# Second MLP with gate and value by Strassen's scheme on blocks of 768 tokens

## The edit

Two chunks and 768 tokens now form a 2 x 2 block problem for each of gate and value: the 512 input features are two halves of 256, the two chunks are the rows, two groups of 384 tokens the columns. Strassen's scheme (Winograd's form) computes the four results from seven block products instead of eight, with four sums of weight blocks (GpSimd, per pair of chunks), four sums of token blocks (GpSimd, per block of tokens), and sums of the products, partly in PSUM and partly by copies to SBUF (ScalarE, `snapshot`) and additions (VectorE, `combine`).

There are three blocks of 768 tokens with six pairs of chunks each. The weights no longer stay in SBUF: each of the 18 pairs loads its gate, value and output weights, sums them and splits them anew. The output products of a pair come during the next pair, three tiles after its fourth step and three after its fifth; each tile sums only over one pair in PSUM, and VectorE adds it to `yacc` in SBUF (`y_sum`). The sum of squares moves from VectorE (one reduction) to GpSimd (three additions). All loops of the second MLP are unrolled.

Left out of the diff below are the tiles' and semaphores' declarations, the norm, the placing of the first block's work inside the first MLP, and the old `second_mlp` of ScalarE and VectorE.

```diff
...
+    TH = 384
+    TB2 = 2 * TH
     NB2 = T // TB2
     C2 = F2 // P
-    LAG2 = 2
+    PB = C2 // 2
+    NP = NB2 * PB
     YT = TB2 // P
-    PIECE = KT * P
-    Q1, Q2 = 2 * C1, 3 * C2
+    WST = 14 * P
+    A11, A12, A21, A22, S2, S3, S4 = (2 * P * i for i in range(7))
+    S1 = A21
+    STEPS = (("X", A11, True), ("Z", A12, True), ("Y", S3, True), ("X", S2, False), ("X", S1, False),
+             ("X", S4, False), ("Y", A22, False))
+    NS = len(STEPS)
...
+        snap = sb("snap", [P, 3, 2, TH], f32, part2)
+        g2f = sb("g2f", [P, 2, TB2], f32, part2)
+        yacc = sb("yacc", [P, YT, DM], f32, part2)
...
+        up_b = {"X": banks[4:6], "Z": banks[6:8], "Y": banks[0:2]}
+        y_b = banks[2:4]
...
+        def t_source(j):
+            if j in (0, 1, 5):
+                k, s = ((0, 0), (1, 0), None, None, None, (1, 1))[j]
+                return xn[:, 2 * k:2 * k + 2, s * TH:(s + 1) * TH]
+            return tf[:, (2, 1, 0, 0, 3)[j - 2], :].rearrange("p (t s) -> p t s", t=2)
...
+            def load_pair(n):
+                c0 = 2 * (n % PB)
+                if n == 0:
+                    sp.wait_ge(s_h, C1 * (NB1 - 1) + 4 + BEGUN)
+                    sp.wait_ge(s_g_used, C1 * (NB1 - 1) + 3 + BEGUN)
+                elif n == 1:
+                    sp.wait_ge(s_g_used, C1 * NB1 + BEGUN)
+                else:
+                    sp.wait_ge(s_up, 2 * NS * (n - 1))
+                for m, src in enumerate((w_gate, w_val)):
+                    for c in range(2):
+                        sp.dma_start(wst_raw[n % 2][:, m, 1, PIECE * c:PIECE * (c + 1)]
+                                     .rearrange("p (t f) -> p t f", t=KT),
+                                     src.rearrange("(t p) f -> p t f", p=P)[:, :, (c0 + c) * P:(c0 + c + 1) * P]
+                                     ).then_inc(s_wst_in[n % 2][m], 16)
+            def load_out(n):
+                c0 = 2 * (n % PB)
+                if n == 0:
+                    sp.wait_ge(s_g_used, C1 * NB1 + BEGUN)
+                else:
+                    sp.wait_ge(s_y, YT * n)
+                for c in range(2):
+                    sp.dma_start(wo_raw[:, c, 1, :], w_out[(c0 + c) * P:(c0 + c + 1) * P, :]).then_inc(s_wo_in, 16)
...
+            for n in range(NP):
+                i, p = n // PB, n % PB
+                if n + 1 < NP:
+                    load_pair(n + 1)
+                if p == 0 and i + 1 < NB2:
+                    load_block2(i + 1)
+                if p == 0 and i > 0:
+                    store_block2(i - 1)
+                load_out(n)
             store_block2(NB2 - 1)
...
+            def weight_sums(n):
+                for m in range(2):
+                    own = wst_raw[n % 2][:, m, 1, :]
+                    part = [own[:, at:at + 2 * P] for at in (A11, A12, A21, A22, S2, S3, S4)]
+                    a11, a12, a21, a22, s2, s3, s4 = part
+                    at = 3 * (2 * n + m)
+                    pool.wait_ge(s_wst_in[n % 2][m], 32 * (n // 2 + 1))
+                    pool.tensor_tensor(s3, a11, a21, ALU.subtract).then_inc(s_wst_part, 1)
+                    pool.wait_ge(s_wst_part, at + 1)
+                    pool.tensor_tensor(a21, a21, a22, ALU.add).then_inc(s_wst_part, 1)
+                    pool.wait_ge(s_wst_part, at + 2)
+                    pool.tensor_tensor(s2, a21, a11, ALU.subtract).then_inc(s_wst_part, 1)
+                    pool.wait_ge(s_wst_part, at + 3)
+                    pool.tensor_tensor(s4, a12, s2, ALU.subtract).then_inc(s_wst_sum, 1)
+            def weight_lo(n):
+                pool.wait_ge(s_wst_hi, 2 * n + 2)
+                pool.tensor_tensor(wst[n % 2][:, 1, 1, :], wst_raw[n % 2][:, 1, 1, :],
+                                   wst[n % 2][:, 1, 0, :].bitcast(f32), ALU.subtract).then_inc(s_wst_lo[1], 1)
...
+            square_sums(0)
+            weight_sums(0)
+            token_sums(0)
+            weight_lo(0)
+            for n in range(NP):
+                i, p = n // PB, n % PB
+                if n + 1 < NP:
+                    weight_sums(n + 1)
+                    weight_lo(n + 1)
+                if i + 1 < NB2 and p == 0:
+                    square_sums(i + 1)
+                if i + 1 < NB2 and p == 4:
+                    token_sums(i + 1)
...
+            def weight_hi(n, m):
+                act.wait_ge(s_wst_sum, 2 * n + m + 1)
+                act.activation(wst[n % 2][:, m, 0, :], wst_raw[n % 2][:, m, 1, :], ACT.Copy).then_inc(s_wst_hi, 1)
+            def out_hi(n):
+                act.wait_ge(s_wo_in, 32 * (n + 1))
+                act.activation(wo[:, :, 0, :], wo_raw[:, :, 1, :], ACT.Copy).then_inc(s_wo_hi, 1)
+            def snapshot(n, which, k, m):
+                act.wait_ge(s_up, up_done(n, k, m))
+                if n > 0:
+                    if m == 0:
+                        act.wait_ge(s_c, 6 * (n - 1) + (1, 3, 5)[which])
                     else:
-                        act.wait_ge(s_y_tile, (YT - 1) * i + t + 1)
-                    act.activation(ysb[:, t, :], y_b[t][:, :], ACT.Copy).then_inc(s_y_act, 1)
+                        act.wait_ge(s_g2, 4 * (n - 1) + (1, 2, 4)[which])
+                act.activation(snap[:, which, m, :], up_b["XYX"[which]][m][:, 0:TH], ACT.Copy).then_inc(s_snap, 1)
+            def silu_of(n, which):
+                own = g2f[:, which // 2, which % 2 * TH:(which % 2 + 1) * TH]
+                if which == 1:
+                    act.wait_ge(s_up, up_done(n, 5, 0))
+                    if n > 0:
+                        act.wait_ge(s_g2lo, 2 * n - 1)
+                    act.activation(own, up_b["X"][0][:, 0:TH], ACT.Silu).then_inc(s_silu, 1)
+                else:
+                    act.wait_ge(s_c, 6 * n + (1, 0, 5, 3)[which])
+                    act.activation(own, own, ACT.Silu).then_inc(s_silu, 1)
+            def g_hi(n, c):
+                act.wait_ge(s_g2, 4 * n + 3 + c)
+                if n > 0:
+                    act.wait_ge(s_y, YT * n)
+                act.activation(g2[:, c, 0, :], g2f[:, c, :], ACT.Copy).then_inc(s_g2hi, 1)
+            def pair_end(n):
+                silu_of(n, 2)
+                g_hi(n, 0)
+                out_hi(n)
+                g_hi(n, 1)
+            def pair(n):
+                i, p = n // PB, n % PB
+                later_block, more = p == PB - 1 and i + 1 < NB2, n + 1 < NP
+                if n > 0:
+                    pair_end(n - 1)
+                if p == 0 and i > 0:
+                    token_hi(i, 5)
+                    token_hi(i, 6)
+                if p == 1 and i + 1 < NB2:
+                    norm_hi(i + 1)
+                snapshot(n, 0, 0, 0)
+                snapshot(n, 0, 0, 1)
+                silu_of(n, 0)
+                if later_block:
+                    token_hi(i + 1, 0)
+                    token_hi(i + 1, 1)
+                snapshot(n, 1, 2, 0)
+                snapshot(n, 1, 2, 1)
+                if later_block:
+                    token_hi(i + 1, 2)
+                snapshot(n, 2, 3, 0)
+                snapshot(n, 2, 3, 1)
+                if later_block:
+                    token_hi(i + 1, 3)
+                if more:
+                    weight_hi(n + 1, 0)
+                    weight_hi(n + 1, 1)
+                if p == 0 and i + 1 < NB2:
+                    norm(i + 1)
+                if p == 1 and i + 1 < NB2:
+                    norm_root(i + 1)
+                silu_of(n, 3)
+                if later_block:
+                    token_hi(i + 1, 4)
+                silu_of(n, 1)
...
+            def token_lo(i, j):
+                dve.wait_ge(s_thi, NS * i + j + 1)
+                dve.tensor_tensor(t_slot(j, 1), t_source(j), t_slot(j, 0).bitcast(f32), ALU.subtract
+                                  ).then_inc(s_tlo, 1)
+            def weight_lo(n):
+                dve.wait_ge(s_wst_hi, 2 * n + 1)
+                dve.tensor_tensor(wst[n % 2][:, 0, 1, :], wst_raw[n % 2][:, 0, 1, :],
+                                  wst[n % 2][:, 0, 0, :].bitcast(f32), ALU.subtract).then_inc(s_wst_lo[0], 1)
+            def out_lo(n):
+                dve.wait_ge(s_wo_hi, n + 1)
+                dve.tensor_tensor(wo[:, :, 1, :], wo_raw[:, :, 1, :], wo[:, :, 0, :].bitcast(f32), ALU.subtract
+                                  ).then_inc(s_wo_lo, 1)
+            def combine(n, which):
+                k, kind, c = ((1, "Z", 0), (4, "X", 3), (6, "Y", 2))[which]
+                for m in range(2):
+                    dve.wait_ge(s_up, up_done(n, k, m))
+                    dve.wait_ge(s_snap, 6 * n + 2 * which + m + 1)
+                    held = snap[:, which, m, :]
+                    if m == 0:
+                        if n > 0:
+                            dve.wait_ge(s_g2lo, 2 * n - 1 + c // 2)
+                        dst = g2f[:, c // 2, c % 2 * TH:(c % 2 + 1) * TH]
+                    else:
+                        dst = held
```

(197 more changed lines are left out.)

352 lines of the change are left out of this document (130 added, 222 removed).

## What the kernel has to compute

```python
# attention: q, k, v are (4, 8, 576, 64); a local part (|i - j| < 4) plus a part on means of 4 positions
x = attention.transpose(0, 2, 1, 3).reshape(2304, 512)
# first MLP, w_in 512 x 2048, w_out 2048 x 512
h = x @ w_in
x = (np.maximum(h, 0.0) + alpha * np.minimum(h, 0.0)) @ w_out
# second MLP, w_gate and w_val 512 x 1536, w_out 1536 x 512
rms = np.sqrt(np.mean(x * x, axis=-1, keepdims=True) + 1e-06)
xn = x / rms * rms_g
g = xn @ w_gate
silu = g * (1.0 / (1.0 + np.exp(-g)))
val = xn @ w_val
return (silu * val) @ w_out
```

## Where the time went without the edit

| | before |
|---|---|
| median of 3 runs | 1011.8 us (1010.08 to 1012.62) |
| profiled execution, span | 1007.8 us |
| TensorE matmuls busy (instructions) | 986.0 us, 98% (7207) |
| TensorE weight loads busy | 941.7 us, 93% |
| VectorE busy | 528.3 us, 52% |
| ScalarE busy | 407.0 us, 40% |
| GpSimd busy | 113.4 us, 11% |
| TensorE's share of the chain that ended last | 88% |
| share of `up2`'s matmuls, of `down2`'s, in that chain | 30%, 15% |
| DMA traffic | 52.19 MB |

### Profiler output for the unedited kernel

How to read it: one execution, slowest core, us unless ns; L and a number is a source line. 1 busy time by engine, 2 the same in 40 slices (tenths; PEclk the granted TensorE clock), 3 DMA queues, 4 the chain that set the end, 5 groups by cost and what they waited for, 6 DMA issues and landing times.

```text
span 1007.8 us, 19333 instructions
## 1 busy us (share of the span) xinstructions
PE 986.0 (98%) x7207; PEld 941.7 (93%) x7207; DVE 528.3 (52%) x961; ACT 407.0 (40%) x960; POOL 113.4 (11%) x122
## 2 busy tenths in 40 slices
PE   8899999999999999999999999999999999999998
PEld 7888999998999999999999999999999999999997
DVE  6887875765766758667456455234234234234211
ACT  6656544444444444444456344223223223223211
POOL 4665300002100012000011221000000000000000
PEclk9999999999999999999999999999999999999999
DMA  8931311013201032010154400100100100000000
GB/s 166 270 92 37 95 37 45 25 43 84 49 19 47 12 101 60 20 49 2 39 187 147 128 1 28 36 1 27 36 0 29 34 0 31 31 0 31 1 1 31
DMA packets 98801, 52.19 MB, mean 52 GB/s; under 512 B 60565, under 2 KB 92841, under 8 KB 98729
## 3 DMA queue, kind: packets, MB, share of 16 engines
q1 hardware_dynamic: 94584, 50.14, 17.8%
q10 hardware_dynamic: 4144, 1.03, 0.7%
HBM read 41.72 MB, written 9.44 MB: 51 GB/s over the span
## 4 chain that ended last, share of the span: by engine, by line
PE 88%; DVE 7%; issue 3%; ACT 2%; DVEq 0%; POOL 0%; POOLq 0%; ACTq 0%
PE banks L1266 30%; PE banks L1193 18%; PE banks L1179 17%; PE banks L1281 15%; PE banks L1160 2%; DVE pos L968 1%; PE banks L1144 1%; PE banks L1136 1%; PE banks L1122 1%; PE banks L1131 1%; PE banks L1165 1%; PE banks L1148 1%; ACT W_front L658 0%; PE banks L1229 0%; DVE g1lo L975 0%
## 5 line engine op out<-in xcount | busy, mean ns | idle before, releaser
L1266 PE MATMUL banks<-xnhi,W_front 128*128 128x384 f32 x672 | 176.0, 335 | 0.0
L1017 DVE TENSOR_TENSOR g<-banks,silu 128x384 f32<-128x384 f32 x72 | 40.1, 556 | 234.7 <-ACT silu L769 234.6
L1193 PE MATMUL banks<-g1hi,W_front 128*128 128x288 f32 x640 | 145.2, 303 | 0.0
L1179 PE MATMUL banks<-xhi,W_front 128*128 128x288 f32 x640 | 144.5, 303 | 0.0
L769 ACT ACTIVATE silu<-banks 128x384 f32<-128x384 f32 x72 | 35.4, 492 | 257.8 <-PE banks L1266 257.8
L1266 PEld LDWEIGHTS banks<-xnhi,W_front 128*128 128x128 f32 x672 | 121.9, 188 | 1.3
L968 DVE SCALAR_TENSOR_TENSOR pos<-neg,coef,pos 128x288 f32<-128x288 f32 x128 | 77.2, 603 | 80.3 <-ACT neg L726 80.2
L1266 PE MATMUL banks<-xnlo,W_front 128*128 128x384 f32 x336 | 112.4, 335 | 0.0
L1193 PEld LDWEIGHTS banks<-g1hi,W_front 128*128 128x128 f32 x640 | 107.2, 188 | 2.1
L1179 PEld LDWEIGHTS banks<-xhi,W_front 128*128 128x128 f32 x640 | 108.0, 190 | 0.7
L725 ACT ACTIVATE pos<-banks 128x288 f32<-128x288 f32 x128 | 52.2, 408 | 130.2 <-PE banks L1179 129.9
(11 more groups left out here) (156 smaller groups left out, 1903.7 us busy)
## 6 DMA issues: line engine op xcount, KB each, us to landing
W_raw<-in_moe_w_out_dram SPq DMA_DIRECT2D x26, 256.0 KB, 4.7
x_scratch<-xbuf SPq DMA_DIRECT2D x8, 576.0 KB, 3.6
xn<-x_scratch SPq DMA_DIRECT2D x6, 768.0 KB, 4.5
out_dram<-ysb SPq DMA_DIRECT2D x18, 256.0 KB, 2.1
vwin<-in_v_dram SPq DMA_DIRECT2D x90, 51.0 KB
W_raw<-in_moe_w_in_dram SPq DMA_DIRECT2D x16, 256.0 KB, 5.2
q_tok<-in_q_dram SPq DMA_DIRECT2D x56, 72.0 KB, 2.1
v<-in_v_dram SPq DMA_DIRECT2D x26, 144.0 KB
```

The costliest lines, as they stand in the source:

```text
L1017: dve.tensor_tensor(g2[:, c % 2, :], val_b[c % 2][:, 0:TB2], silu[:, c % 2, :], ALU.mult).then_inc(s_g2, 1)
L1179: last = pe.matmul(hb[c % 2][:, 0:TB1], w, x[:, t, :], start=(t + j == 0), stop=(t == KT - 1 and j == 2))
L1193: last = pe.matmul(acc[t][:, 0:TB1], w, g[:, c % 3, :], start=(c == 0 and j == 0), stop=(c == C1 - 1 and j == 2))
L1266: last = pe.matmul(bank[:, 0:TB2], w, x[:, t, :], start=(t + j == 0), stop=(t == KT - 1 and j == 2))
```

## Expected

TensorE was taken to bound the second MLP, with slack on VectorE. From 1011.8 us, minus 37.6 for dropped matmuls, plus 12 for block stalls, 6 for pair 1 and 3.5 at the end: 995.7, predicted 996 us, range 983 to 1013.

## Timing with the edit

New time over old: 1.0104, so slower.

| | before | after |
|---|---|---|
| median of 4 runs | 1011.53 us (1010.08 to 1012.62) | 1021.97 us (1019.63 to 1022.86) |
| ratio after / before, 95% interval | | 1.0104, 1.0087 to 1.012 |
| profiled execution, span | 1007.8 us | 1020.4 us |

A forecast was written before the change was run, and what follows sets the result against it.

The forecast's parts named there:

- That GpSimd and VectorE slow each other: Second MLP's pairs: weight chain takes 26 us instead of 20, losing 56 us, ending near 1040 us; chance of slower 0.12.
- TensorE's saving, 37.6 us: Second MLP: 216 up matmuls go over 18 pairs, at 0.174 us each, all on the path.
- A steady pair: Second MLP: a pair needs 22.9 us of TensorE, and all else must fit into that.
- The chain of weights in a steady pair: Load 8 us, GpSimd sums 5.6, ScalarE's rounding 2, GpSimd's remainder 4.8: some 20 us, barely inside the pair.
- Pair 1: Weight load waits for the first MLP's end, and pair 0 has only 14.6 us of matmuls: about 6 us lost.
- The boundaries: VectorE's work reaches up to 22 us where extra work joins: about 4 us stall per 768-token block, 12 in all.
- The end: Last pair's combine, product and splits stand before its output products: 3.5 us more.

The follow-up runs named there:

- the best version: Changed kernel plus 256-element GpSimd parts, later squares and norm, pair 1's and last output weights early, last pair reordered with idle hidden-value buffer; tokens 5 and 6 unmoved: 996.39 us.

## Looking back

### Why the prediction was wrong: what TensorE saved was right, what stood behind GpSimd was left out

**The main cause.** The change puts 226 us of GpSimd work beside VectorE (113.4 us busy before, 339.5 after). A VectorE instruction that reads two operands in SBUF and begins while a GpSimd instruction reads SBUF does nearly all its work after that one has ended: beside GpSimd instructions of 4.2 and 4.3 us it took 3.68 us instead of 0.46 for a remainder of 288 elements, and 4.19 instead of 0.95 for one of 768. Where TensorE waits on what stands next in VectorE's order, the time is lost. With the same GpSimd work in instructions of 256 elements the changed kernel took 1011.3 us instead of 1022.0; in the best version small and long instructions were 996.4 and 1010.4 us. With GpSimd only filling those tiles it took 991.4 us, below the forecast, so up to 30.6 us are GpSimd's, its own length on the chains included. In the profiled executions 9.8 us of them lie in the first MLP's last half-batch, 5.8 between the second MLP's first matmul and pair 1's first output product, and 14.1 at the two block boundaries, which then lose nothing.

**The step that failed.** The sum charged nothing to the first MLP's last half-batch, in which the first norm, token sums and weight sums of the second MLP now run. It grew from 52.7 to 69.0 us, by 16.3: TensorE stood idle for 11.2 us more, and its matmuls, as many as before, took 5.0 us longer at a mean granted clock of 0.93 instead of 1.00. Two things made it: ScalarE, in order, stood before its squares until the first 1.5 MB of tokens had landed (moving the squares two chunks later gave 5.8 us back), and GpSimd held VectorE's relu or remainder in some of the chunks (with small instructions this stretch was 6.2 us shorter, with fills 9.8). That GpSimd and VectorE slow each other was named, but only as a way in which every pair's chain of weights might outlast the pair's 22.9 us; it doesn't, and the pairs that lose are those with work outside the routine.

**TensorE's saving, 37.6 us, was right.** A steady pair takes 22.86 us, as forecast (22.9), against 4 x (4.18 + 2.08) = 25.0 us before. Over 18 pairs that is 39 us. TensorE's busy time still fell by only 22.6 us, since the matmuls around its idle times ran at a lower granted clock.

**The chain of weights in a steady pair** was put at some 20 us, inside the pair, and stays hidden: pairs follow each other without a gap. In one of them it took 17.6 us, from the issue of the load at 643.6 to the end of GpSimd's remainder at 661.3.

**Pair 1**, put at 6 us, cost 11.2: from the first matmul at 571.3 to the first output product at 606.2 us are 34.9 us, and the matmuls in it (pair 0's, pair 1's first four steps, the norm's) would take 14.6 + 8.4 + 0.7 = 23.7 at full clock. The step missed that VectorE's split of pair 1's gate weights stands ahead of pair 0's combine, so that the load stops pair 0 too, and that ScalarE's snapshot stands behind GpSimd's square sums. Of the 11.2 us, 8.4 are idle and 2.8 slower matmuls at a granted clock of 0.90. Loading earlier and splitting later gave only 3.2 us; with GpSimd's short instructions the same stretch took 5.2 us more, with fills 5.8 less.

**The boundaries**, put at 4 us per block and 12 in all, cost 7.8 + 6.3 = 14.1 us. The sum was near, by luck and a wrong reason: not VectorE's load of work but GpSimd, under which one split of 768 elements took 4.2 us each time. With fills in place of GpSimd's sums VectorE had the same work, and nothing was lost there. TensorE's idle is 4.4 and 4.2 us of the 7.8 and 6.3; the rest is slower matmuls, at granted clocks of 0.92 and 0.96.

**The end**, put at 3.5 us, cost 7.9: 5.8 us of idle, and 2.1 us because the last 36 matmuls took 10.32 us, where 36 take 8.24 in the steady pairs. The granted clock was 0.81 from 1002 to 1020 us, a mean of its two levels (1.2 and 2.4 GHz), and 1.00 from 986 to 1002, ahead of the idle. The cause of the idle is the order of VectorE's queue and the single buffer of the hidden values, not the late load that the chain of waits names: loaded early, the kernel took 1023.4 us; with the order changed as well, 1020.1, with 2.5 us of idle left. In the best version, where the hidden values of the last pair have an idle buffer too, the idle there is 1.3 us and the granted clock 1.00.

**The account of the profiled executions**: 2.6 us behind before the last half-batch (the other variants begin it at 499.3 to 502.5 us, so this may be scatter), + 16.3 + 11.2 + 14.1 + 7.9 - 39.3 = 12.8, where the spans differ by 12.6 us. Of the 49.5 us lost in the four places some 34 are idle of TensorE and some 15 slower matmuls; the sum had 21.5 us for three of the places and no term for the clock.

**What the best version shows.** With small GpSimd instructions, later squares and norm, early weights and a reordered last pair the scheme takes 996.4 us, 1.4% less than the kernel before. On the way to it the place of the norm's steps in the second pair of a block was worth 8.2 us, and putting the splits of tokens 5 and 6 back ahead of the snapshots, with the next block's squares, 5.6 us (alone, in the changed kernel, moving them behind had cost 12.6). How much each of the other edits is worth in that version wasn't measured.

### What to carry to other kernels

Work given to a GpSimd that was idle isn't free: list VectorE's instructions with two SBUF operands in the stretches where it will run, and keep GpSimd's instructions short where VectorE is in TensorE's way, or where it only writes leave them long; where GpSimd itself is what is waited for, short ones cost time. Cost the first, the last and the boundary units of a pipeline apart from the steady one, and in each engine's order look at what stands behind an instruction that waits. A wait in the chain names the last of several; moving that one alone may give nothing.

### What the runs showed of the hardware

- A VectorE instruction with two SBUF operands that begins under a reading GpSimd instruction ends 0.3 us after it with 288 elements, 0.8 with 768, 1.9 with 1792, nearly its own undisturbed time. So the hold goes by the length of the GpSimd instruction under way: the longest split of a token block took 4.19 us beside one of 4.28, 1.49 with parts of 0.9, and 0.96 with fills of up to 1.6.
- Output sums with one operand in PSUM took 0.68 us beside GpSimd or alone.
- The hold works in the other order too: a sum of 768 elements on GpSimd, begun 0.16 us behind a VectorE split of 1792 elements that took its usual 2.02 us, took 3.51 us instead of 1.83.
- After an idle of TensorE its granted clock fell: it was 0.81 over the last 18 us of the changed kernel, which begin with 5.8 us of idle, and 1.00 over the 16 us ahead of it.
- Both engines pay: GpSimd's 1792 elements took 4.6 us at once and 6.3 us in seven parts, VectorE's turns between them included, and the kernel was still 10.7 us faster.
